# Attention and routed experts: two of four query tiles transposed by DMA and VectorE instead of TensorE

### What does this kernel compute?

```
q_pool = q.reshape(B, H, S // 2, 2, D).mean(axis=3)
scores = matmul(q_pool, k.T) / sqrt(D)
attn = exp(scores - max(scores)); attn /= sum(attn) + 1e-9
x = matmul(attn, v)                       # [4, 576, 512] over all heads
e = argmax(x @ w_gate), or the previous row's expert where sigmoid(x @ w_local) >= 0.5
p = softmax(x @ w_gate)[e]
out = p * (relu(x @ w1[e]) @ w2[e])
```

### What does the change do?

TensorE transposes only tiles 2 and 3 of a head, two chunks to a bank: five bursts instead of nine. For tiles 0 and 1, ScalarE writes the exponentials in another order, so that each of four destinations' 32-key groups stands together. Sixteen DMAs on SyncE's queue, 72 KB each, then carry them between groups of 32 partitions in SBUF (`crossed`, one buffer), and VectorE transposes 32x32 blocks of it into `pT`, one instruction a tile. The DMAs wait for the exponentials of tiles 0 and 1 and for the block transposes of the head before. One `qsum` copy and half of the software ring for DMAs go.

```diff
+TURNED = 2
+PARTS = P // 32
+PART = SEQ // PARTS
+BURSTS = (KC + 1) // 2
-    qsum = sb("qsum", [P, 2, 2, NQ])
+    qsum = sb("qsum", [P, 2, NQ])
+    crossed = sb("crossed", [P, TURNED, PARTS, PART])
...
+    def chunks(b):
+        return range(2 * b, min(2 * b + 2, KC))
+    def wait_crossed(eng, f):
+        eng.wait_ge(crossed_in[f % 2], 16 * PARTS ** 2 * (f // 2 + 1))
+    def wait_turned(eng, f):
+        eng.wait_ge(tile_turned, TURNED * (f + 1))
...
+        def cross(f):
+            for i in range(TURNED):
+                wait_round_used(sp, f, i)
+            if f:
+                wait_turned(sp, f - 1)
+            for to in range(PARTS):
+                for of in range(PARTS):
+                    sp.dma_start(crossed[32 * to:32 * (to + 1), :, of, :],
+                                 probs[f % 2][32 * of:32 * (of + 1), 0:TURNED, to * PART:(to + 1) * PART]).then_inc(crossed_in[f % 2], 16)
...
         for f in PHASES:
             p, side = f // 2 + 1, f % 2
+            if scored(f):
+                cross(f)
...
-        def turn(f, c):
+        def turn(f, b):
...
-            for i in range(FULL):
-                last = nc.tensor.transpose(dst[:, i * P:(i + 1) * P], probs[side][:, i, c * P:(c + 1) * P], ident[:])
+            at = 0
+            for c in chunks(b):
+                for i in range(TURNED, FULL):
+                    last = nc.tensor.transpose(dst[:, at:at + P], probs[side][:, i, c * P:(c + 1) * P], ident[:])
+                    at += P
...
+            wait_turned(pe, f - 1)          # in weigh
...
             if weighed(f):                  # TensorE's phase loop
                 turn(f, 1)
-                turn(f, 2)
             if scored(f):
                 score(f, 1)
...
-                turn(f, 3)
-                turn(f, 4)
+                turn(f, 2)
             if scored(f):
                 score(f, 2)
-            if weighed(f):
-                turn(f, 5)
...
-                turn(f, 6)
-                turn(f, 7)
+                turn(f, 3)
...
-                turn(f, 8)
+                turn(f, 4)
                 weigh(f)
...
+        def by_part(side, i, first, last):  # ScalarE, output of the exponential
+            across = probs[side][:, i, :].rearrange("p (to c a) -> p c to a", to=PARTS, c=KC)
+            return across[:, first:last]
...
+            if i < TURNED:
+                if f >= 2:
+                    wait_crossed(act, f - 2)
+                first, rest = by_part(side, i, 0, 6), by_part(side, i, 6, KC)
...
+        def turn_tile(f, i):                # VectorE
+            if i == 0:
+                wait_crossed(dve, f - 1)
+                wait_turn(dve, f, 0)
+            nc.vector.transpose(pT[:, :, i * P:(i + 1) * P].rearrange("p c (of b) -> p of c b", of=PARTS),
+                                crossed[:, i].rearrange("p of (c a) -> p of c a", c=KC)).then_inc(tile_turned, 1)
...
             if scored(f):                   # VectorE's phase loop
                 take_max(f, 0)
-            if weighed(f):
-                save_t(f, 2)
             if scored(f):
                 take_max(f, 1)
             if weighed(f):
-                save_t(f, 4)
+                turn_tile(f, 0)
             if scored(f):
                 take_max(f, 2)
+            if weighed(f):
+                turn_tile(f, 1)
...
-            if weighed(f):
-                save_t(f, 7)
...
-    nc = _bacc.Bacc("TRN2", target_bir_lowering=False, num_devices=1)
+    nc = _bacc.Bacc("TRN2", target_bir_lowering=False, num_devices=1, dynamic_dma_scratch_size=RING_BYTES)
```

More of the change, by code:

```diff
@@ L36 @@
 LAST = HEADRUNS + 1
-OUT_AFTER = 5
-CODES_AFTER = 5
+TURNED = 2
+PARTS = P // 32
+PART = SEQ // PARTS
+BURSTS = (KC + 1) // 2
+OUT_AFTER = 2
+CODES_AFTER = 2
+RING_BYTES = 8192
 WARM_UP = 16
@@ L119, in numbered @@
             rounds[f, "tail_t"] = len(rounds)
-        for c in range(KC):
+        for b in range(BURSTS):
             if weighed:
-                turns[f, c] = len(turns)
-            if c == OUT_AFTER and projected:
+                turns[f, b] = len(turns)
+            if b == OUT_AFTER and projected:
                 turns[f, "out"] = len(turns)
@@ L126, in numbered @@
                     turns[f, "out_last"] = len(turns)
-            if c == CODES_AFTER and f == EARLY_FROM + 1:
+            if b == CODES_AFTER and f == EARLY_FROM + 1:
                 turns[f, "codes"] = len(turns)
@@ L205, in attention @@
     ring_free = [sem("ring_free0"), sem("ring_free1")]
+    crossed_in, tile_turned = [sem("crossed_in0"), sem("crossed_in1")], sem("tile_turned")
     two_banks_free, rests_zeroed = [sem("two_banks_free0"), sem("two_banks_free1")], sem("rests_zeroed")
@@ L437, in add_q @@
     def add_q(unit, side, cols=ALL_Q):
-        return unit.tensor_tensor(qsum[:, side, 0, cols], qraw[:, side, 0, cols], qraw[:, side, 1, cols], ALU.add)
+        return unit.tensor_tensor(qsum[:, side, cols], qraw[:, side, 0, cols], qraw[:, side, 1, cols], ALU.add)
     def scale_q(unit, buf, side):
-        unit.tensor_scalar(qsum[:, side, 1], qsum[:, side, 0], SCORE_SCALE, 1.0, ALU.mult, ALU.mult)
-        return unit.tensor_scalar(qstack[buf][:, 0, q_cols(side)], qsum[:, side, 0], SCORE_SCALE, 1.0, ALU.mult, ALU.mult)
+        unit.tensor_scalar(qstack[buf][:, 0, q_cols(side)], qsum[:, side], SCORE_SCALE, 1.0, ALU.mult, ALU.mult)
+        return unit.tensor_scalar(qsum[:, side], qsum[:, side], SCORE_SCALE, 1.0, ALU.mult, ALU.mult)
     def rest_q(unit, buf, side):
-        return unit.tensor_tensor(qstack[buf][:, 1, q_cols(side)], qsum[:, side, 1],
+        return unit.tensor_tensor(qstack[buf][:, 1, q_cols(side)], qsum[:, side],
                                   qstack[buf][:, 0, q_cols(side)].bitcast(F32), ALU.subtract)
     def first_round_q(unit, side, cols):
-        return unit.tensor_scalar(qstack[0][:, 0, stack_cols(side, cols)], qsum[:, side, 0, cols], 1.0, 1.0, ALU.mult, ALU.mult)
+        return unit.tensor_scalar(qstack[0][:, 0, stack_cols(side, cols)], qsum[:, side, cols], 1.0, 1.0, ALU.mult, ALU.mult)
     def first_rest_q(unit, side, cols):
-        return unit.tensor_tensor(qstack[0][:, 1, stack_cols(side, cols)], qsum[:, side, 0, cols],
+        return unit.tensor_tensor(qstack[0][:, 1, stack_cols(side, cols)], qsum[:, side, cols],
                                   qstack[0][:, 0, stack_cols(side, cols)].bitcast(F32), ALU.subtract)
@@ L626, in score_tail @@
             last.then_inc(ring_full, 1)
-        def turn(f, c):
+        def turn(f, b):
             side = (f - 1) % 2
-            dst = bank(f, c)
-            wait_bank(pe, f, c)
-            if c == 0:
+            dst = bank(f, b)
+            wait_bank(pe, f, b)
+            if b == 0:
                 wait_round_used(pe, f - 1, FULL - 1)
-            for i in range(FULL):
-                last = nc.tensor.transpose(dst[:, i * P:(i + 1) * P], probs[side][:, i, c * P:(c + 1) * P], ident[:])
+            at = 0
[3 more added lines that the diff above has]
+                    at += P
             last.then_inc(turn_full, 1)
@@ L663, in weigh @@
                 if c == KC - 3:
-                    wait_turn_used(pe, f, KC - 3)
-                    wait_turn_used(pe, f, KC - 2)
+                    wait_turn_used(pe, f, BURSTS - 2)
                 nc.tensor.matmul(dst[half * DH:(half + 1) * DH, :], v[:, c, :], pT[:, c, :], start=(c < 2), stop=False)
-            wait_turn_used(pe, f, KC - 1)
             for half in range(2):
+                if half == 1:
+                    wait_turn_used(pe, f, BURSTS - 1)
                 cols = slice(half * BANK // 2, (half + 1) * BANK // 2)
@@ L764, in act_program, with save_t @@
     def act_program(act):
-        def save_t(f, c):
-            wait_turn(act, f, c)
-            nc.scalar.activation(pT[:, c, :], bank(f, c), ACT.Copy).then_inc(bank_free(f, c), 1)
+        def save_t(f, b):
+            wait_turn(act, f, b)
+            of, cols = chunks(b), BANK - TURNED * P
+            nc.scalar.activation(pT[:, of.start:of.stop, TURNED * P:BANK],
+                                 bank(f, b)[:, 0:len(of) * cols].rearrange("p (c q) -> p c q", q=cols), ACT.Copy).then_inc(bank_free(f, b), 1)
+        def by_part(side, i, first, last):
+            across = probs[side][:, i, :].rearrange("p (to c a) -> p c to a", to=PARTS, c=KC)
+            return across[:, first:last]
         def take_exp(f, i):
@@ L771, in take_exp @@
             col = 2 * i + side
+            if i < TURNED:
+                if f >= 2:
+                    wait_crossed(act, f - 2)
+                first, rest = by_part(side, i, 0, 6), by_part(side, i, 6, KC)
+            else:
+                first = probs[side][:, i, 0:2 * THIRD].rearrange("p (a b) -> p a b", a=2)
+                rest = probs[side][:, i, 2 * THIRD:SEQ]
             if f == 0 and i == 0:
@@ L774, in take_exp @@
             act.wait_ge(max_ready, QT * p + side * FULL + i + 1)
```

(18 more changed lines are left out.)

### What did one profiled run look like?

The page is one execution under the profiler, slowest core; times in us unless marked ns, Lnnn a source line. Parts: engine busy times, 40 slices in busy tenths (PEclk is TensorE's granted clock), DMA queues, the critical chain, the costliest instruction groups (busy, mean ns, idle before and its releaser), DMA issues.

```text
span 818.5 us, 14547 instructions
## 1 busy us (share of the span) xinstructions
PE 805.9 (98%) x5319; PEld 530.3 (65%) x5320; DVE 451.1 (55%) x646; ACT 439.7 (54%) x875; POOL 366.0 (45%) x357
## 2 busy tenths in 40 slices
PE   7999999999999999999999999999999999999997
PEld 6787877878878778788788777633433433433433
DVE  5786776756757757767877655622332332332332
ACT  4776765866866767767667662234324324324321
POOL 4975666657647647557558512011221221221221
PEclk9999999999999999999999999999999999999999
DMA  6543253243243242334562004977715385010010
GB/s 232 174 137 99 71 161 101 65 154 103 71 147 102 77 142 88 120 127 120 188 218 46 16 1 157 332 249 231 234 48 182 118 254 180 28 44 20 27 41 30
DMA packets 52550, 100.95 MB, mean 123 GB/s; under 512 B 25406, under 2 KB 25936, under 8 KB 52499
## 3 DMA queue, kind: packets, MB, share of 16 engines
q1 hardware_dynamic: 48643, 88.85, 33.9%
q0 software_dynamic: 3568, 10.23, 3.9%
q10 hardware_dynamic: 288, 1.18, 0.4%
HBM read 90.78 MB, written 9.99 MB: 123 GB/s over the span
## 4 chain that ended last, share of the span: by engine, by line
PE 96%; DVE 1%; ACT 1%; DMA 1%; issue 0%; POOL 0%; ACTq 0%; POOLq 0%
PE psum L596 16%; PE psum L635 15%; PE psum L1460 15%; PE psum L666 14%; PE psum L1482 14%; PE psum L623 4%; PE psum L702 2%; PE psum L650 2%; PE psum L1472 2%; PE psum L684 2%; PE psum L1395 2%; PE psum L670 2%; PE psum L1386 1%; PE psum L1448 1%; PE psum L1496 1%; DVE negmax L981 1%
## 5 line engine op out<-in xcount | busy, mean ns | idle before, releaser
L981 DVE TENSOR_REDUCE negmax<-psum 128x1 f32<-128x1152 f32 x144 | 195.4, 1358 | 64.9 <-PE psum L596 45.6
L596 PE MATMUL psum<-kstack,qstack 128*128 128x384 f32 x756 | 165.5, 354 | 0.2
L635 PE MATMUL psum<-ident,probs 128*128 128x128 f32 x1152 | 159.5, 274 | 0.7 <-ACT pT L767 0.4
L767 ACT ACTIVATE pT<-psum 128x512 f32<-128x512 f32 x192 | 114.6, 597 | 56.0 <-PE psum L635 54.1
L635 PEld LDWEIGHTS psum<-ident,probs 128*128 128x128 f32 x1152 | 134.0, 140 | 14.2 <-issue 6.2
L596 PEld LDWEIGHTS psum<-kstack,qstack 128*128 128x128 f32 x756 | 127.8, 190 | 0.9 <-ACT probs L775 0.7
L1462 PE MATMUL psum<-second,xgT 128*64 128x512 f32 x288 | 127.6, 595 | 0.0
L1460 PE MATMUL psum<-wbuf,xgT 128*64 x288 | 127.5, 595 | 0.0
L775 ACT ACTIVATE probs<-psum,negmax 128x768 f32<-128x768 f32 x128 | 115.6, 903 | 17.8 <-DVE negmax L981 17.6
L1484 PE MATMUL psum<-second,shared 128*64 128x512 f32 x272 | 119.5, 592 | 0.0
L1482 PE MATMUL psum<-wbuf,shared 128*64 x272 | 119.5, 592 | 0.0
(11 more groups left out here) (266 smaller groups left out, 1050.5 us busy)
## 6 DMA issues: line engine op xcount, KB each, us to landing
wbuf<-in_w SPq DMA_DIRECT2D x64, 512.0 KB, 4.3
qraw<-in_q_t SPq DMA_DIRECT2D x31, 576.0 KB, 3.9
kraw<-in_k_t SPq DMA_DIRECT2D x30, 576.0 KB, 3.9
vraw<-in_v_t SPq DMA_DIRECT2D x16, 576.0 KB, 4.2
x_rows<-x_out SPq DMA_DIRECT2D x32, 128.0 KB
second<-in_w SPq DMA_DIRECT2D x8, 512.0 KB, 6.1
kraw<-in_k_t ACTq DMA_DIRECT2D x2, 576.0 KB, 3.7
x_rows<-x_out SPq DMA_DIRECT2D x32, 16.0 KB
```

Of the source, the lines that this page charges most:

```text
L596: last = nc.tensor.matmul(dst[:, third, 0:THIRD], qstack[p % 2][:, part, tile_cols(side, i)], kstack[p % 2][:, side, third * THIRD:(third ...
L635: last = nc.tensor.transpose(dst[:, i * P:(i + 1) * P], probs[side][:, i, c * P:(c + 1) * P], ident[:])
L767: nc.scalar.activation(pT[:, c, :], bank(f, c), ACT.Copy).then_inc(bank_free(f, c), 1)
L981: nc.vector.tensor_reduce(negmax[:, p % 2, col:col + 1], slot(f, i)[:, :, 0:THIRD], AX.XY, ALU.max, negate=True).then_inc(max_ready, 1)
```

### How long did it take before?

| | before |
|---|---|
| median of three runs (819.51, 818.73, 818.76) | 818.76 us |
| span of the profiled execution | 818.5 us |
| PE busy | 805.9 us (98%) |
| DVE busy | 451.1 us (55%) |
| ACT busy | 439.7 us (54%) |
| POOL busy | 366.0 us (45%) |
| PE on the chain that ended last | 96% |
| L635, transposes of probabilities, x1152 | 159.5 us |
| L596, scores of full tiles, x756 | 165.5 us |
| L981, row maximum, x144 | 195.4 us |
| L767, ScalarE's copies to pT, x192 | 114.6 us |
| L985, VectorE's copies to pT, x96 | 65.4 us |
| from 292 to 356 us: PE, DVE, ACT, POOL busy | 64.00, 47.34, 44.89, 41.05 us |
| from 292 to 356 us: granted clock, DMA share | 1.00, 0.33 |

### Faster or slower?

New time over old: 1.1005, so slower.

The changed kernel takes 901.30 us (median of four runs, 899.74 to 902.62) against 819.13 us (four runs): ratio 1.1005, 95% interval 1.0989 to 1.1020. It is 82 us slower. I had forecast 806 us.

What follows compares the result with a forecast made beforehand. TensorE was taken to bound the attention part, with an equally long score-slot chain; gains of at most 0.4 and 0.25 us, less VectorE's possible delay, net about 0.4 us a head, 13 us, giving 806 us, range 793 to 835 us.

Steps and rivals of the forecast that it cites:

- the price of an issue: On SyncE's queue in the attention part: one crossing DMA issue takes 0.46 us with its gap, sixteen 7.4 us.
- the sum for the loop: Crossing with one buffer: 7.4 us issues, 2.0 landing, 3.8 VectorE, together 13.2 us, fitting without reserve.
- the head's pace: Attention part: a head takes 13.6 us after the change, just above the crossing loop's 13.2 us.
- the rival: Crossing: issues at 0.6 us or queued behind key loads, loop about 15.3 us, kernel near 857 us; chance of slower 0.35.
- one head as 14.1 us: Attention part before the change: TensorE busy throughout, one head taking about 14.1 us.
- the freed TensorE work: Attention part: 18 of a head's 36 transposes leave TensorE, some 2.2 us a head, 70 us over 32 heads.
- the two score slots: Score ring: its chain is as long as TensorE's, so a head gains at most 0.4 us plus 0.25 us.
- The traffic: Crossing DMAs: DMA load rises from 0.35 towards 0.7.
- The block transpose: VectorE: two a head at 1.25 us each; the first may delay the third maximum by some 0.1 us.

### Why was the prediction wrong?

**The main cause.** Sixteen DMAs a head carry two tiles between partitions. SyncE issues them one after another at 0.60 us each, which takes 10.2 to 11.6 us. With one buffer they stand in a closed loop: issues, landing (1.5 us after the last issue ends), block transpose (1.37), maximum (1.3), block transpose (1.37), next issues. The loop took 16.7 us in one head, where the kernel before took 15.05 us a head (half of 30.10 us a pair). Two changes show it, each alone: with a second buffer the time fell from 901.3 to 859.6 us, and a pair of heads ahead of the early routing, whose small DMAs go out on the same queue, (a quiet pair) from 33.09 to 29.87 us; with twelve DMAs instead of sixteen the time fell to 843.7 us and the pair to 29.55 us. Half the bytes in sixteen DMAs left the pair at 31.9 to 32.6 us. Of the 80 us that the attention part lost, the eight quiet pairs hold 24, the four pairs of heads beside the early routing 34, the first pair 10.7 and the three others 11.

**The step that failed** is the price of an issue in the sum for the loop: 0.46 us with its gap, read from loads that come from DRAM (0.42 us). The crossing's DMAs, from SBUF on 32 partitions, cost 0.60 us, plus 0.04 of gap, and in ten of the fifteen heads from 120 to 361 us one issue of 0.9 to 2.0 us. The forecast summed 7.4 us of issues, 2.0 of landing and 3.8 of VectorE to 13.2 us, under the head's pace, and so held the crossing to be free; it measured 11.2 + 1.5 + 4.0 = 16.7 us, over it. A nearer row stood in the trace before: the narrow stores from SBUF, at 0.58 us. I had used them for the rival only. That rival (0.6 us an issue, loop 15.3 us, 857 us) named the right mechanism and nearly the right price, and still fell short by 44 us. Part of its 38 us was luck: it compared its loop with 14.1 us a head; against the true 15.05 the same loop would have given 8 us. The measured loop was longer, by the gaps and the long issues, and nothing but the loop was in the sum.

**What neither sum had.**
- *SyncE's queue has other passengers.* Beside the early routing, SyncE waits for the round trips of small DMAs (8.5 us from one store's issue to the next DMA) before it issues the next crossing. Before, SyncE waited as long (9.0 us), and TensorE waited for nothing there. Four pairs of heads lost 34 us there; with these DMAs issued by ScalarE instead, the kernel took 883.4 us, 18 less, and these four pairs lost 14.6 us. The reverse holds too: sixteen unused DMAs a head in the kernel before left quiet pairs at 30.13 us but brought the time to 854.0 us, all of it lost from that stretch on.
- *The first crossing has nothing to hide behind.* The first pair of heads ended 10.7 us late. With the first head left to TensorE, on top of the second buffer and the moved routing DMAs, the time went from 841.4 to 832.9 us.

**A wrong comparison.** I took one head as 14.1 us from a phase without the weighing of the tail; the mean of both kinds is 15.05. So the loop had more room than the forecast gave it, some 1.4 us a head instead of 0.4, and still did not fit.

**What was right.** Only a small part of the freed TensorE work could show, because the two score slots keep nearly the same pace: I forecast 0.4 us a head; with the crossing left out the attention part ended 8.5 us early, and a quiet pair took 29.50 instead of 30.10 us, 0.3 us a head. Hence even a free crossing would have given about 1%. The traffic was no cause: a DMA share of 0.67 beside the kernel before did nothing to its quiet pairs. The block transpose took 1.37 us instead of 1.25, which is small. The Trainium skill, "Vector Engine (DVE) Microarchitecture Reference", section 3.8, has the block transpose sustain one element per cycle per lane; by the 1.33 to 1.36 us of the 1152-element maxima here, which pass as many elements, the trace agrees.

**The clock** granted to TensorE was 0.963 on the mean, against 0.999 before. From 100 to 300 us it was 0.97, against 1.00 before and 1.00 both with the second buffer and with twelve DMAs. From 318 to 323 us it was 0.70, so in part at the lower of its two levels, 1.2 instead of 2.4 GHz: the weighing matmuls of a head at 318.28 us took 4.97 us instead of 3.65. In the four microseconds from 312 to 316 TensorE had been busy for 2.24. With every transpose done twice the mean rose to 0.977 and the time rose too, by 6.5 us. So the low clock came where TensorE waited. Its own share of the 82 us stays open. An estimate bounds it in the quiet stretch: 3% of 200 us is 6 us, where the pairs lost some 18 us, and the loop of the crossing had no step of TensorE's.

**No version beats the kernel before.** The best (two buffers, routing DMAs by ScalarE, first head on TensorE) took 832.9 us, 1.7% more; its attention part ended 10.5 us late, 8.2 of them beside the early routing, and which of its waits makes it was not told apart.

### What carries over to other kernels?

Count the DMAs, not only their bytes, and price an issue by a row with the same kind of source and the same partitions. When data leave an engine for a detour and come back into one buffer, write the detour as a closed loop (issue, landing, use, release) and compare it with the true period of the whole, and look who else stands in the issuing queue: a queue that could be late by 8 us at no cost can't once an engine waits for it. Before all that, ask what the relieved engine can gain at most: here a second chain of the same length left 0.3 us of a freed 2 us.

### What did the runs show of the hardware?

- Issuing one DMA with its source in SBUF on 32 partitions, to 32 other or the same ones, holds SyncE's queue 0.59 to 0.60 us, for 36 or 72 KB and for 32 or 64 rows. Loads from DRAM held it 0.33 us alone and 0.42 us back to back, stores from SBUF on 64 partitions 0.58 us, and, where the crossing went through DRAM, a 1.1 MB store from SBUF on all 128 partitions 0.33 us. So SBUF as the source doesn't make the price by itself; what of it goes by the partitions was not told apart. A load right behind a crossing took 0.58 us too, the two behind it 0.44 and 0.43.
- ScalarE pays the same for its own issues (median 0.62 us), and it computed nothing from 235.5 to 240.8 us while six went out. The Trainium skill, "DMA: Bandwidth & Descriptors", Rules for kernel authors, says that spreading DMAs over engines only saves the sequencer's issue time. The trace agrees for SyncE, whose issues fell from some 11 to 5.4 us a head, but with half of the issues moved to ScalarE the kernel took 912.1 us instead of 901.3, since ScalarE's came just ahead of a copy that TensorE waited for.
- In the fifteen heads from 120 to 361 us, ten batches of sixteen had one issue of 0.9 to 2.0 us, three of them one of 1.5 or more. What it waits for was not found.
- A 72 KB copy within SBUF landed 2.1 us after its issue, one of 36 KB after 1.9 (medians).
- The 64 block transposes of 128x1152 took 1.33 to 1.38 us. The four from 296 to 316 us ran beside GpSimd's additions and scalings on SBUF and took 1.36 to 1.38 us.
